# Expert layer: gates in a scratch of their own, gathered apart from the rows

**Profiler page.** How to read it: one execution, slowest core, us unless ns; L and a number is a source line. 1 busy time by engine, 2 the same in 40 slices (tenths; PEclk the granted TensorE clock), 3 DMA queues, 4 the chain that set the end, 5 groups by cost and what they waited for, 6 DMA issues and landing times.

```text
span 833.3 us, 19063 instructions
## 1 busy us (share of the span) xinstructions
PE 812.5 (98%) x6793; PEld 698.3 (84%) x6793; DVE 475.5 (57%) x1469; ACT 392.6 (47%) x1057; POOL 232.1 (28%) x261
## 2 busy tenths in 40 slices
PE   7899999999999999999999998999999999999996
PEld 5788898898989888898988887888888888888885
DVE  7655576665766657667666576675554435555000
ACT  5575555545455454464554335544334434443442
POOL 5983000000000000000001002186565556556532
PEclk9999999999999999999999998999999999999999
DMA  8764212111122120121100035484545444552100
GB/s 240 218 177 168 77 52 72 33 39 40 52 64 59 33 77 13 53 64 46 45 2 2 27 105 124 151 257 150 165 149 182 153 155 130 153 174 73 40 26 11
DMA packets 54429, 80.21 MB, mean 96 GB/s; under 512 B 11752, under 2 KB 28136, under 8 KB 54210
## 3 DMA queue, kind: packets, MB, share of 16 engines
q1 hardware_dynamic: 47986, 67.57, 27.3%
q0 software_dynamic: 4000, 11.29, 4.1%
q10 hardware_dynamic: 2352, 0.14, 0.2%
HBM read 69.51 MB, written 11.30 MB: 97 GB/s over the span
## 4 chain that ended last, share of the span: by engine, by line
PE 53%; DMA 2%; DVE 1%; issue 0%; ACT 0%; POOL 0%; POOLq 0%; ACTq 0%; DVEq 0%
PE ps_h L1031 17%; PE ps_s L1074 16%; PE ps_h L857 7%; PE ps_y L874 7%; DMA y_scratch<-small 1%; PE ps_out L1074 1%; PE ps_y L964 1%; PE ps_out L964 1%; DMA en_all<-y_scratch,gather_ids 1%; PE ps_s L793 1%; PE ps_out L926 0%; PE ps_out L793 0%; PE ps_out L773 0%; PE ps_s L773 0%; PE ps_out L786 0%
## 5 line engine op out<-in xcount | busy, mean ns | idle before, releaser
L857 PE MATMUL ps_h<-x_hi,win_hi 128*128 128x256 f32 x576 | 163.7, 292 | 1.6 <-ACT x_hi L1186 1.1
L857 PE MATMUL ps_h<-x_lo,win_hi 128*128 128x256 f32 x576 | 158.8, 283 | 0.0
L857 PE MATMUL ps_h<-x_hi,win_lo 128*128 128x256 f32 x576 | 158.6, 283 | 0.0
L1202 ACT CAST gated_hi<-gated 128x256 fp32r<-128x256 f32 x144 | 58.5, 406 | 150.3 <-DVE gated L1478 86.5
L857 PEld LDWEIGHTS ps_h<-x_hi,win_hi 128*128 128x128 f32 x576 | 108.3, 191 | 8.7 <-ACT x_hi L1186 1.6
L1484 DVE TENSOR_TENSOR gated_lo<-gated,gated_hi 128x256 fp32r<-128x256 f32 x144 | 64.5, 448 | 89.1 <-ACT gated_hi L1202 89.1
L874 PE MATMUL ps_y<-wout_hi,gated_hi 128*128 128x512 f32 x288 | 114.8, 399 | 0.0
L874 PE MATMUL ps_y<-wout_hi,gated_lo 128*128 128x512 f32 x288 | 114.4, 397 | 0.0
L874 PE MATMUL ps_y<-wout_lo,gated_hi 128*128 128x512 f32 x288 | 112.7, 391 | 0.0
L857 PEld LDWEIGHTS ps_h<-x_hi,win_lo 128*128 128x128 f32 x576 | 108.1, 191 | 3.0
L857 PEld LDWEIGHTS ps_h<-x_lo,win_hi 128*128 128x128 f32 x576 | 108.0, 191 | 0.0
(11 more groups left out here) (256 smaller groups left out, 1521.0 us busy)
## 6 DMA issues: line engine op xcount, KB each, us to landing
arena<-in_moe_w SPq DMA_DIRECT2D x64, 512.0 KB, 4.6
arena<-in_v SPq DMA_DIRECT2D x40, 128.0 KB, 3.3
y_scratch<-y_sb SPq DMA_DIRECT2D x9, 512.0 KB, 4.0
en_all<-in_moe_w_in SPq DMA_DIRECT2D x16, 256.0 KB, 4.1
arena<-in_v SPq DMA_DIRECT2D x16, 256.0 KB, 3.3
en_all<-in_moe_w_out SPq DMA_DIRECT2D x16, 256.0 KB, 3.8
arena<-in_q SPq DMA_DIRECT2D x31, 128.0 KB, 2.6
arena<-in_k SPq DMA_DIRECT2D x31, 128.0 KB, 3.2
```

The lines of the kernel that those rows point to most:

```text
L857: last = pe.matmul(ps_h[m % 2][:, 0:TB], a[:, c, w], r[:, c, x], start=n == 0, stop=n == 3 * KC - 1)
L1202: act.copy(gh[m % 2][:], gate[:]).then_inc(act_gh, 1)
```

**Starting point.**

| | before |
|---|---|
| median of 3 runs | 833.53 us (833.32 to 833.76) |
| profiled execution | 835.05 us, of which the span of the profile is 833.3 us |
| TensorE busy | 812.5 us (98% of the span) |
| VectorE, ScalarE, GpSimd busy | 475.5, 392.6, 232.1 us |
| GpSimd instructions | 261 |
| GpSimd busy, in tenths, last 13 of 40 equal slices of the span | 6 5 6 5 5 5 6 5 5 6 5 3 2 |
| DMA, mean | 96 GB/s |

**Computes.**

```python
def reference(q, k, v, moe_w_in, moe_w_out, moe2_expert_emb, moe2_tau, moe2_w1, moe2_w2):
    # windowed causal attention: batch 4, 8 heads, 576 positions, head size 64
    x = attention(q, k, v)            # 2304 tokens x 512
    h = x @ w_in                      # 512 -> 2048
    x = (h * clip(h + 3, 0, 6) / 6) @ w_out
    # router and experts
    xn = x / (norm(x) + 1e-6); en = emb / (norm(emb) + 1e-6)
    logits = xn @ en.T / tau
    expert = argmax(logits)           # one of 8 for each token
    gate = softmax(logits)[expert]
    for e in range(8):
        mask = expert == e
        h = maximum(x[mask] @ w1[e], 0)          # 512 -> 1024
        out[mask] = gate[mask] * (h @ w2[e])     # 1024 -> 512
```

**Modification.** The scratch rows become 512 words, and the gates get a scratch of their own, `gate_dram`, one word for each token and one for row 0 of zeros. The rows of a tile and its gates are now gathered by two indirect DMAs with the same indices, and ScalarE's copy of the gates out of the gathered rows goes. For the first two tiles the rows' gathers no longer wait on the gates' store; the gates' gathers do. For tile 2 the rows' gather also stands ahead of the wait on the second gates' store. From tile 5 on, a tile's gates are gathered after the scatter of an earlier tile's output. ScalarE waits on the gates' gather when it scales the rows. The row of zeros takes two stores.

```diff
-        zero_row = y[0:1, :, :].rearrange("p a n -> p (a n)")[:, 0:W]
+        zero_row = y[0:1, 0, :]
...
         def store_gates(eng, t0, t1):
-            eng.dma_start(y_dram[1 + t0 * P:1 + t1 * P, DM:DM + 1].rearrange("(t p) a -> p (t a)", p=P),
+            eng.dma_start(gate_dram[1 + t0 * P:1 + t1 * P, :].rearrange("(t p) a -> p (t a)", p=P),
                           gate_tok[:, t0:t1], allow_slow_non_contiguous=True).then_inc(st_gate, 16)
...
                     sp.dma_start(y_dram[0:1, :], zero_row).then_inc(st_zero, 16)
+                    sp.dma_start(gate_dram[0:1, :], zero_row[:, 0:1]).then_inc(st_zero, 16)
...
                     pool.wait_ge(ld_x[s], 16 * (t // 2))
+                    pool.wait_ge(ld_gate[s], 16 * (t // 2))
                 pool.tensor_copy(gather_ids[:, s:s + 1], ids[:, bass.ds(column(t), 1)]).then_inc(pool_i, 1)
...
+            def fetch_gates(t):
+                n = EARLY_TILES * P if t < AHEAD else TOK
+                pool.indirect_dma_start(gates[:, t:t + 1], None, gate_dram[0:1 + n, :],
+                                        bass.IndirectOffsetOnAxis(ap=gather_ids[:, t % 2:t % 2 + 1], axis=0),
+                                        bounds_check=n, oob_is_err=False).then_inc(ld_gate[t % 2], 16)
...
-            pool.wait_ge(st_zero, 16)
+            pool.wait_ge(st_zero, 32)
             pool.wait_ge(st_y, 16 * (NBLK - 1))
-            pool.wait_ge(st_gate, 16)
             fetch(0)
             fetch(1)
+            pool.wait_ge(st_gate, 16)
+            fetch_gates(0)
+            fetch_gates(1)
             split_x(0)
             split_x(1)
             split_h(0)
...
             pool.wait_ge(st_y, 16 * NBLK)
+            fetch(2)
             pool.wait_ge(st_gate, 32)
-            fetch(2)
+            fetch_gates(2)
             split_h(1)
             fetch(3)
+            fetch_gates(3)
             pool.wait_ge(dve_sc, 3)
             split_x(2)
             put(0)
             fetch(4)
+            fetch_gates(4)
             for t in range(AHEAD, ST):
                 if t + 1 < ST:
                     split_x(t + 1)
...
                 split_h(t)
                 put(t - 1)
+                if t + 3 < ST:
+                    fetch_gates(t + 3)
...
                 act.copy(high, src).then_inc(act_xh2, 1)
-                act.copy(gates[:, t:t + 1], x[t % 2][:, DM:W])
                 act.copy(whole, src).then_inc(act_x, 1)
...
+                act.wait_ge(ld_gate[t % 2], 16 * (t // 2 + 1))
                 act.activation(out_rows[t % 2], rows_in(t)[:], ACT.Copy, scale=gates[:, t:t + 1]).then_inc(act_y, 1)
```

More of the change, by code:

```diff
@@ L52, in reach, with _program @@
         eng.wait_ge(sem, count)
-def _program(nc, q, k, v, w_in, w_out, emb, tau, w1, w2, y_dram, en_dram, out):
+def _program(nc, q, k, v, w_in, w_out, emb, tau, w1, w2, y_dram, gate_dram, en_dram, out):
     B, H, D, S = q.shape
@@ L98, in _program @@
     PAD = 8
-    W = DM + 1
     NC, RAWS = 4, 5
@@ L303, in _program @@
         emb_rows, emb_sq = en[0:E, 3, :], en[0:E, 2, :]
-        zero_row = y[0:1, :, :].rearrange("p a n -> p (a n)")[:, 0:W]
+        zero_row = y[0:1, 0, :]
         w_raw = [en[:, (4 + i) % E, :] for i in range(WR)]
         flat = en[:].rearrange("p e d -> p (e d)")
-        x = [flat[:, i * W:(i + 1) * W] for i in range(2)]
-        xr, hid, hr = flat[:, 2 * W:2 * W + DM], flat[:, 2 * W + DM:2 * W + DM + FE], flat[:, 2 * W + DM + FE:2 * W + DM + 2 * FE]
-        ids, scatter_f, scatter_ids_all = (flat[:, 2 * W + DM + 2 * FE + i * COLS:2 * W + DM + 2 * FE + (i + 1) * COLS]
+        x = [flat[:, i * DM:(i + 1) * DM] for i in range(2)]
+        xr, hid, hr = flat[:, 2 * DM:3 * DM], flat[:, 3 * DM:3 * DM + FE], flat[:, 3 * DM + FE:3 * DM + 2 * FE]
+        ids, scatter_f, scatter_ids_all = (flat[:, 3 * DM + 2 * FE + i * COLS:3 * DM + 2 * FE + (i + 1) * COLS]
                                            for i in range(3))
@@ L398, in _program @@
         pool_i, pool_si = sem("pool_gather_ids"), sem("pool_scatter_ids")
-        ld_x = [sem(f"ld_x{i}") for i in range(2)]
+        ld_x, ld_gate = ([sem(f"ld_{n}{i}") for i in range(2)] for n in ("x", "gate"))
         pe_x, act_xh2, act_x, pool_x = sem("pe_xT"), sem("act_xT_hi"), sem("act_xT"), sem("pool_xT_lo")
@@ L494, in store_y @@
                     sp.wait_ge(e, blk + 1)
-                sp.dma_start(y_dram[1 + blk * TB:1 + (blk + 1) * TB, 0:DM].rearrange("(t p) d -> p t d", p=P),
+                sp.dma_start(y_dram[1 + blk * TB:1 + (blk + 1) * TB, :].rearrange("(t p) d -> p t d", p=P),
                              y[:]).then_inc(st_y, 16)
@@ L1231, in evict @@
                 if blk == 1:
-                    act.wait_ge(st_zero, 16)
+                    act.wait_ge(st_zero, 32)
                 act.copy(y[:, 0, :], ps_y[0][:]).then_inc(ev_y[0], 1)
@@ L1535, in evict @@
                 if blk == 1:
-                    dve.wait_ge(st_zero, 16)
+                    dve.wait_ge(st_zero, 32)
                 dve.tensor_copy(y[:, 1, :], ps_y[1][:]).then_inc(ev_y[1], 1)
@@ L1829, in attention_mlp_experts @@
     E = w1.shape[0]
-    y_dram = nc.dram_tensor("y_scratch", (TOK + 1, DM + 1), F32, kind="Internal").ap()
+    y_dram = nc.dram_tensor("y_scratch", (TOK + 1, DM), F32, kind="Internal").ap()
+    gate_dram = nc.dram_tensor("gate_scratch", (TOK + 1, 1), F32, kind="Internal").ap()
     en_dram = nc.dram_tensor("en_scratch", (E, DM), F32, kind="Internal").ap()
-    _program(nc, q, k, v, moe_w_in, moe_w_out, expert_emb, tau, w1, w2, y_dram, en_dram, out)
+    _program(nc, q, k, v, moe_w_in, moe_w_out, expert_emb, tau, w1, w2, y_dram, gate_dram, en_dram, out)
 _INS = ['q', 'k', 'v', 'moe_w_in', 'moe_w_out', 'moe2_expert_emb', 'moe2_tau', 'moe2_w1', 'moe2_w2']
```

**Forecast.** The prediction took TensorE, busy in 98% of the span, to bound the kernel. From 833.5 us it took 6.0 us for the first tile's wait and low clock and added 3.3 us for GpSimd's gathers: 830.8 us, range 827.3 to 833.9.

**After the run.** Change in run time: +0.74%.

| | before | after |
|---|---|---|
| median of 6 runs | 833.42 us (831.09 to 835.31) | 840.13 us (836.91 to 841.34) |
| ratio | | 1.0074 (95% interval 1.0051 to 1.0097): slower |
| span of the profiled execution | 833.3 us | 839.1 us |
| TensorE's waits from 478 us on | 3.2 us, once | 7.1 us in two, the longest 6.2 us |
| second gates' store (256 words) | landed after 1.6 us | landed after 10.5 us |

The change made the kernel 0.74% slower, about 6.2 us. (This ratio and those of the experiments are estimated from all runs; they are not the quotients of the medians, which differ here by 6.7 us.

The account below looks back on a forecast made before the run.

Parts of the forecast that it names:

- The gain at the first tile: First expert tile: rows land at 512.2 us, before TensorE wants them; 3.2 us wait plus 2.8 us low clock go, 6.0 us.
- The clock's share of the gain: Behind the first expert tile's wait: the granted clock of 0.57 over 6.5 us goes, worth about 2.8 us.
- The credit for that gain: First expert tile: the 6.0 us come from the first gather waiting for the ids' cast, not the gates' store's landing.
- GpSimd's price: Tile 3's low half: three gates' gathers ahead of it, 1.5 us each, less 1.2 us margin: 3.3 us of new waiting.
- the prediction's case for slower: Each gates' gather costs GpSimd 2.77 us: 7.1 us waiting plus 2.8 us low clock, 837.4 us; slower by over 0.2%: 0.13.

**Why the prediction was wrong.**

The prediction said 830.8 us, a gain of 2.7 us: 6.0 us won at the first expert tile, 3.3 us lost to GpSimd's additional gathers. Measured were 840.13 us, against 833.42 before: 0.74% slower.

**The main cause of the measured outcome** is the gates' store, not the gathers. In the scratch of its own the 256 gates of the last two token tiles are written as adjacent 4-byte words. Their store landed after 10.5 us instead of 1.6, and while it was under way the other transfers were slow: weight transfers of 512 KB took 11.0 instead of 3.9 us, single packets 3.6 us instead of 0.13 in the worst two microseconds (1.6 us behind the store's issue) and 0.2 to 0.9 us in the eight microseconds that followed. The gather of tile 2's rows took 13.07 us instead of 5.0, TensorE waited 6.2 us for it, and the clock granted to it fell to a mean of 0.69 over the next 6.8 us, another 2.1 us: 8.3 of the 8.4 us lost there. Added alone to the kernel before, 256 adjacent words that nobody reads made it 1.06% slower (0.81 to 1.31%); the same words 64 bytes apart changed nothing (ratio 0.9994, 0.9974 to 1.0014). And with 64 bytes from one gate to the next, the order of the waits and the 25 additional gathers left in, the changed kernel was 0.43% quicker than the kernel before (0.29 to 0.57%).

**The step that failed** is a term that the prediction put at nothing without a reason: the gates' store in its new layout. Its sum, 833.5 - 6.0 + 3.3, prices only the wait that goes and the instructions that the diff adds; it took the layout as free, a change of addresses, and let the store keep its duration. What the runs showed in its place is a store of 10.5 us instead of 1.6, which cost 8.3 us at tile 2; and at the first tile 3.0 us were won, where 5.7 were won with the gates 64 bytes apart. The diff's one line with `gate_dram[1 + t0 * P:1 + t1 * P, :]` put sixteen words into each 64 bytes where before there had been one in 2,052.

On this, the Trainium skill, "DMA: Bandwidth & Descriptors", section "Specifications", says that a DMA moving less than 512 bytes at a time makes a read-modify-write of it. No run here shows the read-modify-write itself. What the runs show is that words of 4 bytes, all of them below that size, landed after 1.6, 2.3, 3.0 and 10.9 us at 64, 32, 16 and 4 bytes from word to word, 256 words each time. That the writes to one stretch of 64 bytes wait for one another in the memory fits these four numbers, but only the landing was seen, not the memory, so that is an inference.

**The gain at the first tile (6.0 us forecast)** rested on the rows landing 7.3 us after the rows' indices are ready, as GpSimd no longer waits for the gates' store. The request went out as forecast: VectorE's cast of the indices ended at 506.5 us in this execution and GpSimd's gather began at 508.7. It then took 7.3 us to land instead of 5.1, while the first gates' store (2,048 adjacent words, 12.5 us) was still under way. The weights were late too: 11.4 us at the median, against 4.6 before and 4.6 to 6.3 in all kernels with the old rows. No run asked for the rows this early beside a store of the old layout, so how much of this delay is the adjacency and how much any long store under way stays open. TensorE still waited 0.93 us for the rows and 1.66 us for ScalarE, which had a cast of weights ahead of the eviction; what was won is 3.0 us: from the issue of the first gates' store to the transposition of the last block's rows it took 22.3 us instead of 25.4. The clock's share of the gain came in full: it was 1.00 behind that wait, against 0.57 over 6.5 us before. With the gates 64 bytes apart, TensorE did not wait for tile 0's rows at all, the clock was 1.00 from 513 to 523 us, and 5.7 us were won there (19.7 us instead of 25.4). So the size of the gain was right, and about half of it was lost again in the kernel as changed.

**The credit for that gain** was put on the order of the waits. With a quick store the gain does not need the new order: with the gates 64 bytes apart and the old waits put back, TensorE did not wait for tile 0's rows either, for the store landed in 7.9 us instead of 11.58, about 1 us behind the indices, and the same 5.7 us were won. That kernel took 833.58 us, the one with the new waits 832.29, both against 836.21 for the kernel before; the intervals of the two overlap, and from the issue of the first gates' store to the end their traces take 331.8 us each.

**GpSimd's price (3.3 us forecast)** was near in size: 2.6 us, as seen once the store was out of the way. It was forecast as one wait, for the low half of tile 3, and came as two, for those of tiles 2 and 3 (1.22 and 1.42 us). A gates' gather took 1.0 to 1.6 us of GpSimd there, as the forecast's 1.5 us has it, and 0.3 us of gap ahead of it, not the 0.8 us on which the prediction's case for slower rested. A second part of the price stood in no term: GpSimd's subtractions for the low halves of the hidden rows took 1.30 us at the mean in the kernels with rows of 512 words, against 1.16 us in those with 513. Why was not tried. Later tiles absorbed the additional work, as forecast: 12.01 us for each tile in both kernels. In the kernel after, these two waits do not show, because TensorE was already later than GpSimd.

**GpSimd's new wait on the gates' store** (6.03 us idle ahead of tile 2's gates' gather) looks like the culprit in its timeline and is not: the kernel before with the added adjacent store has no such wait, and TensorE waits 6.9 us all the same, for the rows themselves.

**The prediction's case for slower** had the right sign and came nearer (837.4 us) by luck: its mechanism, GpSimd at 2.77 us for each gather, is not what happened. Slower had a chance of 0.13.

**What to carry to other kernels.**

When a change moves a small store to another layout, price the store anew: look at how close its separate writes fall to one another. 256 adjacent 4-byte words from different partitions took over 10 us to land here, and the bill goes to the other transfers under way; padding each to 64 bytes took it away and cost nothing that was seen. In the profile the sign is that all transfers asked for from one moment on land late while the queue shows few packets for its busy share (136 packets in 2 us at 53.8% before, 8 at 90.4% after); then look at small stores issued just ahead too, not only at large ones. And before a new order of waits gets the credit for a gain, put the old order back: here it made no difference once the store was quick.

**What the runs showed of the hardware.**

- Adjacent 4-byte writes hold up transfers that have nothing to do with them, on GpSimd's queue (a gather of 13.07 us instead of 5.0) as on SyncE's (weights in 11.0 us instead of 3.9; 8 packets in 2 us at a busy share of 90.4%, 3.6 us each). The Trainium skill, "DMA: Bandwidth & Descriptors", section "Back-pressure in remote DMA", tells of stalled writes that stall an engine's other queues as well, for transfers between cores. Here transfers of another queue were late beside a store to the core's own DRAM scratch; whether by the same mechanism no run here shows.
- More distance is not always better for a longer store: 2,048 words landed in 6.7 and 7.9 us at 64 bytes from word to word, in 11.58 us at 2,052 bytes, in 12.5 us adjacent. Why 2,052 bytes is slower than 64 was not tried.
- An indirect gather's time on GpSimd did not follow the size of its rows: 1.0 to 2.1 us for rows of 4 bytes, 1.0 to 2.1 us for rows of 2,048 bytes, both in the kernel after.
